# K and Q loaded six tokens to a partition and turned by identity products in array quarters, with other first steps

### What is the reference?

```python
k_sum = k.reshape(B, H, nb, block, D).max(axis=3)      # block = 32
v_sum = v.reshape(B, H, nb, block, D).mean(axis=3)
scores_l = scale * q @ k.T;  mask_l = |i - j| < 16
scores_s = scale * q @ k_sum.T + log(block)
a = softmax(concat([where(mask_l, scores_l, -1e9), scores_s]))
x = a @ concat([v, v_sum])                             # all heads side by side: 512 wide
h = relu(x @ w_in)                                     # 1024 wide
x = (h * sigmoid(conv3(h, conv_w))) @ w_out
out = x + relu(layernorm(x) * g_ln @ w_ch1) @ w_ch2    # 2048 wide
```

### What was edited?

K and Q of a pair are loaded with partition p holding tokens 6p to 6p+5 of each head (1,536 bytes in one piece, one DMA for both heads where there were two). TensorE then turns them with 24 ordinary products with the identity, each from a 64 x 64 quarter, which write every sixth column. For the first pair the copies of the key windows are split so that those of the first step come first. GpSimd builds the mask's band ahead of clearing the value windows, ScalarE makes one small exponential before it issues the loads of V, three of those loads no longer wait for the clearing, eight warm-up transposes are made in place of 13, and SyncE issues the next K behind the block means of the pair before.

```diff
--- before.py
+++ after.py
@@ -108,6 +108,7 @@
         mv = at("mv", [P, NTT, 2], F32)
         std = at("std", [P, NTT], F32)
         rstd = at("rstd", [P, NTT], F32)
+        spark = at("spark", [P, 1], F32)
         assert place[0] <= Y_AT
         y = at("y", [P, NTT, DM], F32, Y_AT)
         xT = at("xT", [P, NPAIR, 2, S], F32R, XT_AT)
@@ -119,8 +120,9 @@
         kW = [at(f"kW{i}", [P, NQ, KW], F32) for i in range(2)]
         assert place[0] <= XT_AT
 
-        kn = at("kn", [P, 2, T, 2, D], F32, PH_AT)
-        qn = at("qn", [P, 2, T, 2, D], F32)
+        kn = at("kn", [P, 2, 2, T * D], F32, PH_AT)
+        qn = at("qn", [P, 2, 2, T * D], F32)
         vs = at("vs", [P, 2, P], F32)
         VW_AT = place[0] + 7168
         vW = [at("vW0", [P, NQ, P], F32, VW_AT), at("vW1", [P, NQ, P], F32), None]
@@ -184,7 +186,7 @@
         pool_init = sem("pool_init")
         pool_link = sem("pool_link")
         zero_done, mask_done = sem("zero_done"), sem("mask_done")
-        POOL_LINKS = 14
+        IDENT_LINKS, BAND_LINKS = 2, 5
         pad_done = sem("pad_done")
         kn_in = [sem("kn_in0"), sem("kn_in1")]
         qn_in = [sem("qn_in0"), sem("qn_in1")]
@@ -196,6 +198,7 @@
         w_done = sem("w_done")
         ktr_ready, qtr_ready = sem("ktr_ready"), sem("qtr_ready")
         ks_done, kw_done, ksb_done, q_done = sem("ks_done"), sem("kw_done"), sem("ksb_done"), sem("q_done")
+        kw_first = sem("kw_first")
         s_ready = sem("s_ready")
         mx_done, e_done = sem("mx_done"), sem("e_done")
         ra_done, r_done, n_done = sem("ra_done"), sem("r_done"), sem("n_done")
@@ -221,6 +224,16 @@
         w_in_rows = w_in.rearrange("(k p) n -> p k n", p=P)
         w1_cols = w_ch1.rearrange("(c p) f -> p c f", p=P)
 
+        def kq_rows(src, p):
+            b, hp = p // PPB, p % PPB
+            return src[b, 2 * hp:2 * hp + 2].rearrange("h (p t) d -> p h (t d)", t=T)
+        def kq_loads(p):
+            return 16 * (p // 2 + 1) + (16 if p % 2 == 0 else 0)
         def v_windows_in(p):
 
 
@@ -367,19 +380,13 @@
 
                 if p >= 2:
                     sp.wait_ge(ktr_ready, p - 1)
-                b, hp = p // PPB, p % PPB
-                for h in range(2):
-                    sp.dma_start(kn[:, p % 2, :, h],
-                                 k[b, 2 * hp + h].rearrange("(t p) d -> p t d", p=P)).then_inc(kn_in[p % 2], 16)
+                sp.dma_start(kn[:, p % 2], kq_rows(k, p)).then_inc(kn_in[p % 2], 16)
 
             def load_q(p):
 
                 if p >= 2:
                     sp.wait_ge(qtr_ready, p - 1)
-                b, hp = p // PPB, p % PPB
-                for h in range(2):
-                    sp.dma_start(qn[:, p % 2, :, h],
-                                 q[b, 2 * hp + h].rearrange("(t p) d -> p t d", p=P)).then_inc(qn_in[p % 2], 16)
+                sp.dma_start(qn[:, p % 2], kq_rows(q, p)).then_inc(qn_in[p % 2], 16)
 
             def load_v(p):
 
@@ -438,8 +445,8 @@
                     sp.dma_start(out_rows[P * n:P * (n + 1), r], y[:, n, r]).then_inc(o_dma, 16)
 
 
-            sp.dma_start(kn[:, 0, :, 0], k[0, 0].rearrange("(t p) d -> p t d", p=P)).then_inc(kn_in[0], 16)
-            sp.dma_start(qn[:, 0, :, 0], q[0, 0].rearrange("(t p) d -> p t d", p=P)).then_inc(qn_in[0], 16)
+            sp.dma_start(kn[:, 0, 0], kq_rows(k, 0)[:, 0]).then_inc(kn_in[0], 16)
+            sp.dma_start(qn[:, 0, 0], kq_rows(q, 0)[:, 0]).then_inc(qn_in[0], 16)
             load_k(1)
             load_q(1)
             load_k(2)
@@ -455,12 +462,11 @@
             load_v(3)
             for p in range(2, NPAIR):
 
-                if p + 2 < NPAIR:
-                    load_k(p + 2)
                 if 3 < p + 1 < NPAIR:
                     load_v(p + 1)
                 load_vsum(p)
                 if p + 2 < NPAIR:
+                    load_k(p + 2)
                     load_q(p + 2)
                 for n in {4: (0,), 5: (1,), 6: (2,)}.get(p, ()):
                     load_w(n)
@@ -495,6 +501,13 @@
             link(nc.gpsimd.affine_select(out=ident[:], in_=ident[:], compare_op=ALU.not_equal, fill=1.0, base=0,
                                          pattern=[[-1, P]], channel_multiplier=1))
 
+            link(nc.gpsimd.memset(band[:], 0.0))
+            link(nc.gpsimd.affine_select(out=band[:], in_=band[:], compare_op=ALU.is_ge, fill=NEG / SCALE,
+                                         base=-1, pattern=[[1, KEYS + QB]], channel_multiplier=-1))
+            link(nc.gpsimd.affine_select(out=band[:], in_=band[:], compare_op=ALU.is_ge, fill=NEG / SCALE,
+                                         base=2 * WIN - 1, pattern=[[-1, KEYS + QB]], channel_multiplier=1))
             for c in range(3):
 
                 link(nc.gpsimd.memset(vW[c][0:WIN, 0], 0.0))
@@ -509,13 +522,6 @@
             nc.gpsimd.affine_select(out=means[:, MC:MC + 2], in_=means[:, MC:MC + 2], compare_op=ALU.is_ge, fill=0.0,
                                     base=WIN + BLK - 1, pattern=[[BLK, 2]], channel_multiplier=-1).then_inc(means_done, 1)
             pool.wait_ge(means_done, 1)
-            link(nc.gpsimd.memset(band[:], 0.0))
-            link(nc.gpsimd.affine_select(out=band[:], in_=band[:], compare_op=ALU.is_ge, fill=NEG / SCALE,
-                                         base=-1, pattern=[[1, KEYS + QB]], channel_multiplier=-1))
-            link(nc.gpsimd.affine_select(out=band[:], in_=band[:], compare_op=ALU.is_ge, fill=NEG / SCALE,
-                                         base=2 * WIN - 1, pattern=[[-1, KEYS + QB]], channel_multiplier=1))
 
             def block_keys(p):
 
@@ -630,6 +636,14 @@
                 for b0, nb, w0, nw in ((1, NQ - 2, 0, KEYS), (0, 1, WIN, KEYS - WIN), (NQ - 1, 1, 0, KEYS - WIN)):
                     nc.vector.tensor_copy(kW[p % 2][:, b0:b0 + nb, w0:w0 + nw], kq_windows(b0, nb, w0, nw)).then_inc(kw_done, 1)
 
+            def first_window_keys():
+                for b0, nb, w0, nw in ((1, GB - 1, 0, KEYS), (0, 1, WIN, KEYS - WIN)):
+                    nc.vector.tensor_copy(kW[0][:, b0:b0 + nb, w0:w0 + nw], kq_windows(b0, nb, w0, nw)).then_inc(kw_first, 1)
+                for b0, nb, w0, nw in ((GB, GB, 0, KEYS), (2 * GB, GB - 1, 0, KEYS), (NQ - 1, 1, 0, KEYS - WIN)):
+                    nc.vector.tensor_copy(kW[0][:, b0:b0 + nb, w0:w0 + nw], kq_windows(b0, nb, w0, nw)).then_inc(kw_done, 1)
             def means_out(p):
 
                 dve.wait_ge(vm_ready, p + 1)
@@ -696,7 +710,7 @@
                                         ALU.subtract).then_inc(hg_done, 1)
 
             dve.wait_ge(zero_done, 5)
-            dve.wait_ge(pool_link, POOL_LINKS)
+            dve.wait_ge(pool_link, BAND_LINKS)
             for h in range(2):
                 nc.vector.tensor_copy(mask[D * h:D * (h + 1), 1, 0:KEYS],
                                       band[D * h:D * (h + 1), D * h:D * h + KEYS]).then_inc(mask_done, 1)
@@ -707,7 +721,7 @@
             nc.vector.memset(mask[:, 0, 0:WIN], NEG / SCALE).then_inc(mask_done, 1)
             nc.vector.memset(mask[:, 2, KEYS - WIN:KEYS], NEG / SCALE).then_inc(mask_done, 1)
             key_max(0)
-            window_keys(0)
+            first_window_keys()
             dve.wait_ge(mask_done, 6)
             score_max(0)
             key_max(1)
@@ -969,10 +983,15 @@
                 act.wait_ge(cv_done, s + 1)
                 nc.scalar.activation(sg[:, s % 2], tb[:, s % 2], ACT.Sigmoid).then_inc(sg_done, 1)
 
-            nc.scalar.dma_start(kn[:, 0, :, 1], k[0, 1].rearrange("(t p) d -> p t d", p=P)).then_inc(kn_in[0], 16)
-            nc.scalar.dma_start(qn[:, 0, :, 1], q[0, 1].rearrange("(t p) d -> p t d", p=P)).then_inc(qn_in[0], 16)
-            act.wait_ge(pool_init, 1)
-            for dst, src in v_parts(0):
+            nc.scalar.dma_start(kn[:, 0, 1], kq_rows(k, 0)[:, 1]).then_inc(kn_in[0], 16)
+            nc.scalar.dma_start(qn[:, 0, 1], kq_rows(q, 0)[:, 1]).then_inc(qn_in[0], 16)
+            act.wait_ge(zero_done, 1)
+            nc.scalar.activation(spark[:], kW[0][:, 0, 0:1], ACT.Exp)
+            for i, (dst, src) in enumerate(v_parts(0)):
+                if i == 3:
+                    act.wait_ge(pool_init, 1)
                 nc.scalar.dma_start(dst, src).then_inc(v_in[0], 16)
             queries(0, (slice(0, GB), slice(GB, NQ)))
             exps(0)
@@ -1171,9 +1190,16 @@
         def _(pe):
             def transposes(src, dst, done):
 
                 for t in range(T):
-                    ins = nc.tensor.transpose(dst[:, TOK0 + P * t:TOK0 + P * (t + 1)],
-                                              src[:, t].rearrange("p h d -> p (h d)"), ident[:])
+                    for g in range(2):
+                        r = slice(D * g, D * (g + 1))
+                        c = TOK0 + HALF * g + t
+                        for h in range(2):
+                            ins = nc.tensor.matmul(dst[D * h:D * (h + 1), c:c + HALF - T + 1:T],
```

(14 more changed lines are left out.)

### What did one profiled run look like?

How to read it: one execution, slowest core, us unless ns; L and a number is a source line. 1 busy time by engine, 2 the same in 40 slices (tenths; PEclk the granted TensorE clock), 3 DMA queues, 4 the chain that set the end, 5 groups by cost and what they waited for, 6 DMA issues and landing times.

```text
span 469.3 us, 8657 instructions
## 1 busy us (share of the span) xinstructions
PE 456.4 (97%) x3143; PEld 403.6 (86%) x3143; DVE 278.2 (59%) x625; ACT 200.0 (43%) x499; POOL 269.6 (57%) x409
## 2 busy tenths in 40 slices
PE   7899979999999999999999999999999999999997
PEld 6677658999998988989899888989998999899985
DVE  4879885787666877894655443466652334243333
ACT  2979968533334756445333342324310331233110
POOL 3645787999975000077988788780024488878100
PEclk9999999999999999999999999999999999999999
DMA  9988871121201100001122202210020202220003
GB/s 232 185 191 184 191 188 56 46 91 45 91 0 48 43 1 0 1 0 47 51 85 89 88 4 91 89 56 35 1 112 22 70 23 89 90 81 12 0 1 134
DMA packets 61702, 33.61 MB, mean 72 GB/s; under 512 B 44608, under 2 KB 55900, under 8 KB 61660
## 3 DMA queue, kind: packets, MB, share of 16 engines
q1 hardware_dynamic: 57788, 32.09, 24.2%
q10 hardware_dynamic: 3872, 0.97, 0.9%
HBM read 28.72 MB, written 3.15 MB: 68 GB/s over the span
## 4 chain that ended last, share of the span: by engine, by line
PE 87%; DVE 5%; SPq 2%; issue 2%; DMA 1%; ACT 1%; ACTq 1%; POOL 0%; DVEq 0%; POOLq 0%
PE two L1468 9%; PE two L1467 9%; PE two L1466 9%; PE two L1443 8%; PE two L1446 8%; PE two L1445 8%; PE two L1291 5%; PE two L1293 5%; PE two L1292 5%; PE two L1373 5%; PE two L1372 5%; PE two L1371 5%; DVE sm L649 2%; SPq L389 2%; PE two L1276 1%
## 5 line engine op out<-in xcount | busy, mean ns | idle before, releaser
L573 POOL TENSOR_TENSOR asum<-wst 128x256 f32<-128x256 f32 x26 | 23.2, 891 | 92.6 <-PE two L1293 50.2
L1443 PE MATMUL two<-combo,wa 128*128 128x384 f32 x224 | 75.7, 338 | 0.0
L1446 PE MATMUL two<-combo,wa 128*128 128x384 f32 x224 | 75.4, 337 | 0.0
L1468 PE MATMUL two<-wv,h 128*128 128x512 f32 x192 | 75.3, 392 | 0.0
L1467 PE MATMUL two<-wv,h 128*128 128x512 f32 x192 | 75.2, 392 | 0.0
L1445 PE MATMUL two<-combo,wa 128*128 128x384 f32 x224 | 75.2, 336 | 0.0
L1466 PE MATMUL two<-wv,h 128*128 128x512 f32 x192 | 75.0, 391 | 0.0
L536 POOL TENSOR_SCALAR pn<-ex,rinv 128x120 f32<-128x120 f32 x96 | 33.2, 365 | 24.7 <-DVE rinv L662 24.7
L567 POOL TENSOR_TENSOR wa<-asum,wa 128x256 fp32r<-128x256 f32 x52 | 43.5, 837 | 4.3
L602 POOL TENSOR_TENSOR wa<-wst,wa 128x256 fp32r<-128x256 f32 x39 | 29.6, 787 | 26.5 <-ACT wa L1069 26.5
L1291 PE MATMUL two<-xT,win 128*128 128x384 f32 x128 | 43.5, 340 | 0.0
(11 more groups left out here) (114 smaller groups left out, 985.2 us busy)
## 6 DMA issues: line engine op xcount, KB each, us to landing
wst<-in_moe_w_ch SPq DMA_DIRECT2D x26, 512.0 KB, 3.3
vW<-in_v SPq DMA_DIRECT2D x14, 240.0 KB
kn<-in_k SPq DMA_DIRECT2D x15, 192.0 KB, 3.7
qn<-in_q SPq DMA_DIRECT2D x15, 192.0 KB, 3.7
out<-y SPq DMA_DIRECT2D x11, 256.0 KB, 2.0
wst<-in_moe_w_in SPq DMA_DIRECT2D x8, 256.0 KB, 3.5
wst<-in_moe_w_out SPq DMA_DIRECT2D x8, 256.0 KB, 2.8
vW<-vs SPq DMA_DIRECT2D x16, 72.0 KB
```

The source lines that it names most:

```text
L1443: nc.tensor.matmul(o, wk[:, 0, kk], ck[:, 0, kk], start=(first and kk == 0), stop=False, skip_group_check=True)
L1446: ins = nc.tensor.matmul(o, wk[:, 1, kk], ck[:, 0, kk], start=False, stop=(kk == 1), skip_group_check=True)
L1468: ins = nc.tensor.matmul(o, lo, vh, start=False, stop=(f == NFP - 1 and c == 1), skip_group_check=True)
```

### What were the times without the change?

| | |
|---|---|
| time, median of 3 runs | 469.01 us (468.83 to 469.85) |
| time of the profiled execution | 470.99 us |
| its span | 469.3 us |
| TensorE busy | 456.4 us (97%) |
| VectorE busy | 278.2 us (59%) |
| GpSimd busy | 269.6 us (57%) |
| ScalarE busy | 200.0 us (43%) |
| granted TensorE clock | 1.00 |
| DMA packets | 61702, of them under 512 B 44608 |

### What was expected?

The prediction took attention to run on a TensorE with little room, busy 18.78 of 20 us at 40 to 60 us. Sum: 469.0 + 10 (turns) - 3.5 (DMA waits) - 0.9 (start) - 3 (idle time) = 471.6 us, range 466 to 476.

### Faster or slower?

Run time went up by 1.5%.

The changed kernel takes 477.23 us (median of 4 runs, 476.52 to 478.06), the kernel before beside it 469.43 us (median of 4, 468.83 to 473.51). The ratio is 1.0148 (95% interval 1.0087 to 1.0209): slower by 1.5%. The profiled executions took 476.68 and 470.99 us, so they lie 5.7 us apart where the medians lie 7.8 apart; what follows explains the 5.7. Their spans are 475.0 and 469.3 us, and the difference arises in attention: the first product of the second stage starts at 76.57 us where it started at 70.93.

What follows compares the result with a forecast made beforehand.

Steps and rivals of the forecast that it cites:

- A turn costs 0.7 us more, 14 turns 10 us: Attention, TensorE: 48 passes replace six transposes, 1.4 to 1.7 us a turn; 14 turns behind the first pair add 10 us.
- The strongest way to a faster kernel that I named: Attention: quarters overlap so turns cost as before; DMA and start gains remain, about 466 us; faster by over 0.2% had 0.31.
- Some 3 us fall into idle time: Attention, TensorE: of the 10 us added by the turns, some 3 us fall into idle time that exists.
- Fewer waits for the DMA, 3.5 us: Attention: larger K and Q pieces, earlier block means; 2.3 us of waits before outputs and 1.2 us of queueing come off.
- The start gains 0.9 us: Start: early table load and split window copy allow ScalarE's copy of Q at about 7.4 instead of 8.31, 0.9 us less.

### Why the direction was right and the size wrong

The forecast was 471.6 us, range 466 to 476. Measured were 477.2 us, beside 469.4 us for the kernel before. In this part a turn is the turning of K or of Q of one pair by TensorE, and a block is 256 of TensorE's instructions, which arrive by one DMA transfer of 16,384 bytes.

**The main cause.** TensorE ran out of instructions. The change makes each turn of 12 instructions one of 96 that takes the same time. So TensorE used up a block in 4.0 to 5.3 us in attention, where it took 6.2 to 7.8 us before. The block that it began at 50.35 us, for example, lasted 4.4 us, and the next came after 5.4. Over all block borders in attention, start to next start sums to 8.7 us, where the kernel before has 0.1; 6.7 us of it are marked idle. The kernel before with only the six transposes replaced by the 24 products took 475.5 us beside 470.2; the changed kernel with only the loads and transposes put back took 470.4 us. With the large value loads cut to a tenth from the fourth pair on, the time across block borders behind 30 us fell from 4.9 to 1.0 us.

**"A turn costs 0.7 us more, 14 turns 10 us."** This step failed, and with it the silent one that bringing 84 more instructions a turn costs nothing. I took the time from start to next start of groups of 16 and of 24 passes and divided it, which gave 33 to 36 ns a pass (29 without their overhead) and 1.4 to 1.7 us a turn. Measured, the 48 passes take 0.86 us for K and 0.75 for Q, 16 to 18 ns a pass, where the six transposes took 0.81 and 0.77. Array time went up by 0.03 us a pair. The strongest way to a faster kernel that I named, quarters that overlap so well that a turn costs what it did, was what happened on the array, and for it I gave about 466 us (469.0 less the 3.5 and 0.9 us below is 464.6). So the forecast had the right sign by luck: the term that gave it is close to nothing, and the one that was real, 8.7 us at block borders, wasn't in the sum.

**"Some 3 us fall into idle time."** About borne out, though for the standstills and not for array work. From the first scores to the second stage TensorE's marked waits for other engines and for data by DMA fell from 5.6 to 1.9 us (the waits of the next item are among them). In the kernel before with only the transposes replaced they fell too, to 2.9 us. The likely reason is that a TensorE that stands still for instructions comes later to the results that it used to wait for.

**"Fewer waits for the DMA, 3.5 us."** Too large, and its reason is not shown. The waits before two groups of output products, 1.83 us (for the block means by DMA) and 0.51 us, became one of 0.61 us, so 1.7 of the 3.7 us above are these. I put that down to lighter loads and SyncE's new order. But in the kernel before with only the transposes replaced, which has neither, the wait of 1.83 us is gone as well:

```profile
73.73 0.69 PE L1280 MATMUL two<-pts,vW 120*64 120x64 f32 x16 [0.62 <-DVE vs L638]
```

With the old loads and transposes and the new order, 0.98 us of it stayed. The DMA share from 40 to 60 us did fall, from 0.86 to 0.71, but no run shows what that alone is worth.

**"The start gains 0.9 us."** Right in kind: the copy of Q came at 7.77 us instead of 8.31 and the first scores at 8.43 instead of 8.95, so 0.5 us. Not all of the table load's 1.28 us was gained: the trace now puts ScalarE's wait before the copy down to TensorE's turn of Q.

**A term that I did not have.** The clock. TensorE stood still from 11.40 to 13.54 us, and from 14.3 to 17.7 us the granted clock was 0.50, the lower level of 1.2 GHz. The row of 14 to 18 us shows it as a mean (0.57, the number behind the five engines):

```profile
14.00:18.00 4.00, 4.00 (x95) 3.15 (x88) 1.83 (x12) 2.42 (x9) 1.33 (x5) 0.57 0.67 210
```

The 24 means passes took 1.44 us there and 0.79 at the upper level, the K turn 1.50 and 0.86, so 1.3 us. In the kernel with thinned value loads the standstill of 2.75 us was followed by the same mean of 0.57. In the repeated run of the changed kernel two standstills of 1.40 and 1.38 us were followed by no fall, and the time was no better (478.2 us), because other standstills were longer. That the standstill brought the fall is likely but not shown. The fall is a small part of the loss: of the changed kernel's four runs, the one with a mean granted clock of 1.000 still took 476.5 us, the others (0.995 to 0.996) 476.7 to 478.1.

**The sum.** 8.7 us at the block borders and 1.3 for the clock, less 0.5 at the start and 3.7 of waits for others that went, is 5.8 us. The second stage starts 5.6 us later, and the span is 5.7 us longer. That it closes so well is in part chance, since the waits are marked idle times, which go by modelled ends.

**What would have shown it.** The page of the kernel before has 26 packets on a queue of kind "instruction", and the trace shows one each 6 to 8 us in attention (at 42.01, 49.82 and 56.17 us, for example). I counted the passes that the change adds and priced them only as array time, never as instructions to be brought.

### What carries over to other kernels?

An operation split into many small ones can cost nothing on the array and still lose time, since TensorE's instructions come by DMA in blocks of 256, and late where the DMA engines are busy with data. Count the instructions that TensorE runs through per microsecond there: in this kernel 256 in 4.4 us with the DMA engines 0.71 busy was too fast, 256 in 7.0 to 7.5 us with a share of 0.86 was not. The mark of it is a standstill inside a group with "issue" as its releaser, at a distance of a multiple of 256 instructions from the next such one. When TensorE loses time so, waits for other engines and for data can vanish without anything having become faster.

### What was not expected of the hardware?

- 48 passes over 64 x 64 quarters (64 columns) run in 0.75 to 0.86 us, 16 to 18 ns each; between starts of groups the score products (120 columns) take 33 to 36 ns a pass and the output products 38 to 39.
- At the six standstills, after the block's transfer had ended, 1.2 to 1.6 us more passed until TensorE went on (38.13 to 39.74 us, 54.24 to 55.76 us in the changed kernel).
- The transfer of a block took 0.9 to 1.8 us in the changed kernel's attention. With the DMA share near 0.7 it started 2.4 us on average after the block before it was taken up (1.1 to 3.3 us, seven blocks from 34 to 66 us), and with most of the value loads left out (a share of 0.54 from 40 to 60 us) after 1.4 us (0.6 to 2.2 us).
- Writing every sixth column of PSUM cost nothing that shows: with contiguous columns, in the kernel before with the quarter products, a K turn is 0.86 us from start to start (45.05 to 45.91 us), as in the changed kernel.
